# Attention, mixture of experts and FFN on one core: eight w1 loads issued by ScalarE in place of SyncE

## The chip, the cores and the metric

The kernel runs on one core of a Trainium2 chip. The metric is the device time of one execution in microseconds, as the median of several runs. All data are float32.

## The reference

Three stages follow each other. The first is a recurrent attention with a decaying state, per batch (4), head (8) and time step (768), head dimension 48. The second is a soft mixture of 8 experts over the 3072 x 384 result, with w1 of 8 x 384 x 1024 and w2 of 8 x 1024 x 384. The third is an FFN with an ELU.

```python
for t in range(S):
    kt, vt, rt = (k[:, :, t], v[:, :, t], r[:, :, t])
    cur = np.einsum('bhd,bhe->bhde', u[None] * kt, vt)
    y[:, :, t] = np.einsum('bhd,bhde->bhe', rt, state + cur)
    state = w[None, :, :, None] * state + np.einsum('bhd,bhe->bhde', kt, vt)
...
d = softmax(logits, 0); slot_input = (d.T @ x).reshape(E, 4, D)     # logits = x @ phi
for e in range(E):
    h = np.maximum(slot_input[e] @ w1[e], 0.0)
    slot_out[e] = h @ w2[e]
x = softmax(logits, 1) @ slot_out
...
h = x @ w_in
g = np.where(h > 0.0, h, np.exp(np.minimum(h, 0.0)) - 1.0)
return g @ w_out
```

The softmax lines are shortened here; the rest is the reference's.

## The kernel before

The sequence is cut into 6 chunks of 128 steps. A chunk has 4 units, one per batch; unit `un` is chunk `un // 4`, batch `un % 4`. Two units are half a chunk (`g` is 0 or 1). Each engine has its own list of instructions, written out by hand, and the lists meet at semaphores.

For a unit, TensorE turns k and r (line 603), GpSimd scales k (`k_to_nat`, line 529) and multiplies k by u and by r (`products`, lines 538 and 540), VectorE sums these products to `bonus` (line 1028), and ScalarE writes the diagonals of the scores from `bonus` (line 1283). TensorE makes the scores (line 643), VectorE puts them in under a mask (line 1041), TensorE multiplies them by v (line 686). ScalarE copies the result to `y_T` (line 1289) and the turned k to `k_pair` (line 1277). VectorE copies the turned r to `r_pair` (line 1035). GpSimd and ScalarE work two units ahead of the result: in unit `un` they treat the bonus and the diagonals of `un + 2`.

ScalarE's list for a unit is: copy of y_T of `un` (waits for `y_done`), copy of k_pair of `un + 2` (waits for TensorE's turn of k), eight diagonals of `un + 2` (wait for `bonus`).

The loads come one chunk ahead. SyncE's list (`load_chunk`, line 405) has, for each half, three groups of DMAs: v, behind a wait until the unit before this half is done (`y_done`, line 411), then k and r of the next chunk, behind waits for the buffers of k_raw and r_raw. Each of v, k and r is three DMAs (lines 376 to 378) with rows of 48 floats, 192 bytes. For chunks 1 to 4 a DMA of w1 follows (line 421, issued in line 402): two thirds of one expert's w1, 128 rows of 8 KB, 1 MB. The remaining thirds are issued at the start and in the last chunk. w1 is needed only by the expert stage (line 826), which waits for all of it. It has its own place in memory, so none of its loads waits for anything.

ScalarE issues DMAs too: k and v of the first half and u at the start, and two small moves of G at 170 us. Behind the attention follow the experts (lines 826 to 855), with w2 loaded by SyncE as buffers come free, and the FFN (lines 911 to 980).

Of the kernel before, what the change touches and what calls it, by code (L numbers as in the profile page):

```python
# [29 lines left out]
def wait_for(eng, sem, value):  # L30

    if isinstance(value, int) and value <= 0:
        return
    eng.wait_ge(sem, value)


def attention_moe_ffn_kernel(nc, r, k, v, w, u, phi, w1, w2, w_in, w_out, out):
# [3 lines left out]
    E = w1.shape[0]  # L41
# [8 lines left out]
    KD = DM // P  # L50
# [9 lines left out]
    with ExitStack() as ctx:  # L60
# [6 lines left out]
        def place(name, shape, dt):  # L67
            n = 4
            for s in shape[1:]:
                n *= s  # L70
            t = nc.alloc_sbuf_tensor_at(name, shape, dt, offset=cursor[0])
            cursor[0] += (n + 31) // 32 * 32
            return t
# [53 lines left out]
        w1_sb = place("w1_sb", [P, E * KD, F1], F32)  # L127
# [96 lines left out]
        def sem(name):  # L224
            return ctx.enter_context(nc.semaphore(name))
# [10 lines left out]
        w1_loaded = sem("w1_loaded")  # L236
# [97 lines left out]
        w1_dram = w1.rearrange("e (p c) f -> e p c f", p=P)  # L334
# [14 lines left out]
        def move_G(eng, n, j):  # L349
            eng.dma_start(G_T[j * GW:(j + 1) * GW, n * BANK:(n + 1) * BANK].bitcast(F32),  # L350
                          G_parts[(n - 1) * GW:n * GW, j % 2, :].bitcast(F32)).then_inc(G_moved[n], 16)
# [5 lines left out]
        def chunks(eng, body):  # L357

            body(0, True, False)
            with eng.Fori(1, CHUNKS - 1) as c:  # L360
                body(c, False, False)
            body(CHUNKS - 1, False, True)

        def attention(body):

            for c in range(CHUNKS):
                body(c, c == 0, c == CHUNKS - 1)
# [4 lines left out]
        def load(eng, out, x, c, g, loaded):  # L372

            bs, t0 = slice(2 * g, 2 * g + 2), c * P
            even, odd = (x[rev, bs].rearrange("b t i d -> t b i d") for rev in range(2))
            eng.dma_start(out[:, 0, bs, :, 0:D], even[t0:t0 + P]).then_inc(loaded[g], 16)  # L376
            eng.dma_start(out[0:HP, 1, bs, :, 0:D], odd[t0 + HP:t0 + P]).then_inc(loaded[g], 16)  # L377
            eng.dma_start(out[HP:P, 1, bs, :, 0:D], odd[t0:t0 + HP]).then_inc(loaded[g], 16)  # L378


        w_halves = [(slice(two * HP, two * HP + HP),
                     wcol[two * HP:two * HP + HP, :].rearrange("p (e two rev) -> p two rev e", two=2, rev=2)[:, two])
# [5 lines left out]
        @block.sync  # L388
        def _(sp):
            def load_r(c, g):  # L390
                load(sp, r_raw, r_dram, c, g, r_loaded)

            def load_k(c, g):
                load(sp, k_raw, k_dram, c, g, k_loaded)

            def load_v(c, g):
                load(sp, v_sb, v_dram, c, g, v_loaded)

            def load_w1(experts, thirds):

                for e in experts:
                    sp.dma_start(w1_sb[:, e * KD + thirds.start:e * KD + thirds.stop, :], w1_dram[e][:, thirds, :]
                                 ).then_inc(w1_loaded, 16)

            def load_chunk(c, first, last):


                for g in range(2):
                    un = c * B + 2 * g
                    if un > 0 and not (last and g == 1):  # L410
                        sp.wait_ge(y_done, un)
                        load_v(c + g, 1 - g)
                    if not last:
                        sp.wait_ge(bonus_ready, un + 2)
                        sp.wait_ge(k_scaled, un + 2)
                        sp.wait_ge(k_turned, un + 2)
                        load_k(c + 1, g)
                        sp.wait_ge(r_turned, un + 2)
                        load_r(c + 1, g)
                    if not first and not last:  # L420
                        load_w1([2 * (c - 1) + g], slice(0, 2))
                    if last and g == 0:
                        load_w1(range(2, E), slice(2, KD))

            sp.wait_ge(cleared, 1)
            for half in range(2):
                sp.dma_start(wcol[half * HP:half * HP + D, :], w_cols, allow_slow_non_contiguous=True
                             ).then_inc(w_loaded, 16)
            load_r(0, 0)
            load_k(0, 1)  # L430
            load_r(0, 1)
            load_v(0, 1)
            load_w1(range(2), slice(2, KD))
            sp.wait_ge(cleared, 3)
            for half in range(2):
                for two in range(2):
                    sp.dma_start(phi_sb[half * HP:half * HP + D, 2 * two:2 * two + 2], phi_rows[half, two]
                                 ).then_inc(phi_loaded, 16)
            attention(load_chunk)

            def load_w2(e):
                sp.dma_start(w2_sb[e][:, :, :], w2_dram[e]).then_inc(w2_loaded[e], 16)


            sp.wait_ge(bonus_ready, UNITS)
            sp.wait_ge(r_turned, UNITS)
            load_w2(0)
            sp.wait_ge(kv_done, UNITS - B)
            sp.wait_ge(k_turned, UNITS)
            sp.wait_ge(A_done, UNITS)  # L450
            load_w2(1)
            sp.wait_ge(y_done, UNITS)
            load_w2(2)
            sp.wait_ge(x_used, 1)
            load_w2(3)
            sp.wait_ge(x_used, 2)
            load_w2(4)
            sp.wait_ge(h_done, 1)
            load_w2(5)
            load_w2(6)  # L460
            sp.wait_ge(h_done, 2)
            load_w2(7)
            for n, cols in enumerate((slice(0, BANK), slice(BANK, F2))):
                sp.dma_start(w_in_sb[:, :, cols], w_in_dram[:, :, cols]).then_inc(w_in_loaded[n], 16)
            sp.wait_ge(so_done, 1)
            for n in range(W_OUT_PIECES):
                part = slice(n * KF2 // W_OUT_PIECES, (n + 1) * KF2 // W_OUT_PIECES)
                sp.dma_start(w_out_raw[:, part, :], w_out_dram[:, part, :]).then_inc(w_out_loaded[n], 16)

            sp.wait_ge(G_parts_ready, 2)
            for n in range(1, F2 // BANK):
                for j in range(2 if n == 1 else GROUPS):
                    move_G(sp, n, j)

            def store_group(i, first, last):
                for b in range(B):
                    sp.wait_ge(out_ready, i * B + b + 1)
                    sp.dma_start(out_dram[b, bass.ds(i * P, P)], out_sb[:, b]).then_inc(stored[b], 16)  # L480

            chunks(sp, store_group)
            for b in range(B):
                sp.wait_ge(stored[b], 16 * CHUNKS)
# [788 lines left out]
        def _(act):  # L1273
# [5 lines left out]
            def diagonals(un, i, two):  # L1279
                act.wait_ge(bonus_ready, un + 1)  # L1280
                wait_for(act, y_done, un - 1)
                for h in range(two, H, 2):
                    m = act.activation(scores[:, i, h, :], ident if h < H // 2 else ident_swap, ACT.Copy,  # L1283
                                       scale=bonus[:, i, h:h + 1])
                m.then_inc(diag_done, 1)

            def y_to_sbuf(un, b):
                act.wait_ge(y_done, un + 1)
                act.copy(y_T[:, :, b * P:(b + 1) * P].rearrange("p (two q) t -> p two q t", two=2),
                         ps_y[:, :, 0:2 * P].rearrange("p two (q t) -> p two q t", q=2)).then_inc(yT_ready, 1)  # L1290
# [21 lines left out]
            def attend_chunk(c, first, last):  # L1312
                for b in range(B):
                    un, i = c * B + b, b % 2
                    if not (last and b == B - 1):
                        y_to_sbuf(un, b)
                    if last and b == 1:
                        early_exponentials()
                    if last and b == 2:
                        exponentials_to_sbuf()  # L1320
                    if not (last and b >= 2):
                        k_to_sbuf(un + 2)
                        diagonals(un + 2, i, 0)
                        diagonals(un + 2, i, 1)

            def early_exponentials():
                act.wait_ge(top_ready, 1)
                act.wait_ge(lT_kept, EARLY_CHUNKS)
                act.activation(logits_T[:, 0:EARLY_CHUNKS, :], logits_T[:, 0:EARLY_CHUNKS, :], ACT.Exp,
                               bias=neg_top[:, 0:1]).then_inc(exp_T_ready, 1)  # L1330
# [133 lines left out]
```

## Time and profile before

| what | us |
|---|---|
| median of 3 runs | 396.96 |
| the three runs | 396.96, 393.19, 398.29 |
| the profiled execution | 397.75 |
| its span, first to last instruction | 396.0 |

The profile shows one execution. Times in its rows are microseconds from the start of the span. A row of the timeline gives start, duration, engine, line, operation, what is written from what, and how many instructions are merged in it; in brackets stands how long the engine was idle before, and what ended the wait. An engine with a q behind its name (SPq, ACTq) is its queue of DMA issues; the duration there is that of the issue, not of the transfer. PE is TensorE, DVE VectorE, ACT ScalarE, POOL GpSimd, SP SyncE. In the trace the name w_sb stands for w1_sb.

### The profile page before, as it was taken

The numbers are of one execution on the slowest core, as the hardware profiler recorded it, in microseconds if no ns is written. First come the engines' busy times: TensorE is split into PE (matmuls) and PEld (weight loads), VectorE is DVE, ScalarE is ACT, GpSimd is POOL, SyncE is SP. The second block draws the span as 40 slices with busy tenths as digits, with TensorE's granted clock in tenths as the row PEclk, the third lists the DMA queues.
The fourth block names the chain that finished last, engine by engine and source line by source line (L and its number), as shares of the span: only waits on it lengthen the run. The fifth ranks groups of instructions, "written<-read, shape, count | busy, mean of one in ns | idle before, by whom it ended". The sixth has DMA issues, their size and how long they took to land.

```text
span 396.0 us, 11438 instructions
## 1 busy us (share of the span) xinstructions
PE 376.7 (95%) x4373; PEld 335.6 (85%) x4373; DVE 267.1 (67%) x513; ACT 219.8 (55%) x498; POOL 106.1 (27%) x136
## 2 busy tenths in 40 slices
PE   5988999999968999999999999999999999999997
PEld 3877889898856454389999999999999999999996
DVE  3787778886754730499966776677766776677671
ACT  2686778787773121478664446444654465455541
POOL 5887778777750000256400000000000000000000
PEclk9899999999998999999999999999999999999999
DMA  9978899998999989940001002000200020002002
GB/s 171 227 136 164 211 230 233 240 248 208 257 354 424 413 318 398 402 109 2 0 30 52 2 0 79 0 0 0 79 0 0 0 79 0 0 0 81 1 2 79
DMA packets 87280, 51.80 MB, mean 131 GB/s; under 512 B 77776, under 2 KB 83024, under 8 KB 85200
## 3 DMA queue, kind: packets, MB, share of 16 engines
q1 hardware_dynamic: 82816, 50.26, 42.9%
q10 hardware_dynamic: 4432, 1.11, 1.4%
q8 instruction: 19, 0.31, 0.3%
q14 instruction: 13, 0.11, 0.1%
HBM read 45.86 MB, written 4.72 MB: 128 GB/s over the span
## 4 chain that ended last, share of the span: by engine, by line
PE 78%; SPq 8%; DMA 4%; POOL 3%; issue 3%; DVE 3%; ACT 0%; POOLq 0%; DVEq 0%
PE psum L976 17%; PE psum L978 17%; PE psum L977 16%; PE psum L911 6%; DMA r_raw<-in_r_dram 4%; SPq L376 3%; PE psum L846 3%; PE psum L603 3%; PE psum L826 3%; SPq L377 2%; PE psum L643 2%; PE psum L686 2%; SPq L378 2%; POOL k_raw L540 2%; PE psum L656 1%
## 5 line engine op out<-in xcount | busy, mean ns | idle before, releaser
L978 PE MATMUL psum<-w_out_hi,elu_lo 128*128 128x384 f32 x372 | 125.8, 338 | 0.0
L976 PE MATMUL psum<-w_out_hi,elu_hi 128*128 128x384 f32 x372 | 125.7, 338 | 0.0
L977 PE MATMUL psum<-w_out_lo,elu_hi 128*128 128x384 f32 x372 | 125.3, 337 | 0.0
L1403 ACT ACTIVATE exp_h<-psum 128x512 f32<-128x512 f32 x96 | 57.6, 600 | 97.6 <-PE psum L911 97.4
L1249 DVE SCALAR_TENSOR_TENSOR elu<-psum,neg_part 128x512 f32<-128x512 f32 x96 | 66.3, 690 | 57.0 <-ACT neg_part L1390 57.0
L977 PEld LDWEIGHTS psum<-w_out_lo,elu_hi 128*128 128x128 f32 x372 | 69.8, 188 | 3.9
L976 PEld LDWEIGHTS psum<-w_out_hi,elu_hi 128*128 128x128 f32 x372 | 70.4, 189 | 0.0
L978 PEld LDWEIGHTS psum<-w_out_hi,elu_lo 128*128 128x128 f32 x372 | 69.9, 188 | 0.0
L1241 DVE TENSOR_TENSOR elu_lo<-elu,elu_hi 128x512 fp32r<-128x512 f32 x96 | 67.0, 698 | 0.6
L1283 ACT ACTIVATE scores<-ident_wide,bonus 128x128 f32<-128x128 f32 x192 | 58.8, 390 | 6.0 <-DVE bonus L1028 5.8
L1390 ACT ACTIVATE neg_part<-exp_h 128x512 f32<-128x512 f32 x96 | 60.1, 627 | 1.7 <-DVE elu L1249 1.3
L1041 DVE COPY_PREDICATED scores<-mask,psum 128x512 f32<-128x512 uint32 x48 | 33.2, 736 | 18.9 <-PE psum L643 17.8
L1262 DVE CAST elu_hi<-elu 128x512 fp32r<-128x512 f32 x96 | 43.2, 450 | 0.6
L911 PE MATMUL psum<-c_T,G_T 128*128 (+1 forms) x96 | 37.5, 396 | 0.2 <-DVE G_T L1228 0.2
L686 PE MATMUL psum<-scores,v_sb 64*64 64x128 f32 (+1 forms) x768 | 26.3, 247 | 2.3 <-issue 1.9
L643 PE MATMUL psum<-r_pair,k_pair 48*64 48x128 f32 (+1 forms) x768 | 21.2, 245 | 6.6 <-DVE r_pair L1035 3.6
L584 POOL TENSOR_TENSOR w_out_lo<-w_out_raw,w_out_hi 128x384 fp32r<-128x384 f32 x16 | 17.6, 1104 | 32.4 <-ACT w_out_hi L1385 32.4
L529 POOL TENSOR_TENSOR k_nat<-k_raw,k_table 128x384 f32<-128x384 f32 x23 | 23.2, 1008 | 9.4 <-PE psum L667 7.0
L686 PEld LDWEIGHTS psum<-scores,v_sb 64*64 64x64 f32 x768 | 22.9, 135 | 3.3 <-issue 3.3
L538 POOL TENSOR_TENSOR k_raw<-k_raw,u_row 128x384 f32<-128x384 f32 x22 | 22.2, 1007 | 11.2 <-DMA r_raw<-in_r_dram 9.2
L643 PEld LDWEIGHTS psum<-r_pair,k_pair 48*64 48x64 f32 x768 | 18.7, 133 | 7.5 <-issue 7.4
L540 POOL TENSOR_TENSOR k_raw<-k_raw,r_raw 128x384 f32<-128x384 f32 x22 | 22.1, 1006 | 1.7
(156 smaller groups left out, 409.4 us busy)
## 6 DMA issues: line engine op xcount, KB each, us to landing
w<-in_moe_w_dram SPq DMA_DIRECT2D x8, 1536.0 KB, 9.7
w_sb<-in_moe_w_dram SPq DMA_DIRECT2D x8, 1024.0 KB, 5.9
out_dram<-out_sb SPq DMA_DIRECT2D x24, 192.0 KB, 1.9
w_sb<-in_moe_w_dram SPq DMA_DIRECT2D x8, 512.0 KB, 6.4
w_out_raw<-in_moe_w_out_dram SPq DMA_DIRECT2D x4, 768.0 KB, 15.9
r_raw<-in_r_dram SPq DMA_DIRECT2D x12, 192.0 KB, 3.2
r_raw<-in_r_dram SPq DMA_DIRECT2D x24, 96.0 KB, 3.6
w_in_sb<-in_moe_w_in_dram SPq DMA_DIRECT2D x1, 2304.0 KB, 17.2
```

What stands on the lines that cost most here:

```text
L643: m = pe.matmul(ps_A[two][e0:e0 + HP, a, cols], k_pair[rows, i, a, e0:e0 + HP], r_pair[rows, i, a, cols], start=True, stop=True, skip_grou ...
L686: m = pe.matmul(ps_y[e * HP:e * HP + HP, two, q * P + cols.start:q * P + P], v_sb[rows, q, b, 2 * e + two, :], scores[rows, i, h, cols], s ...
L911: pe.matmul(banks[4 + f % RING][:, :], G_T[:, f * P:(f + 1) * P], c_T[:, bass.ds(i * BANK, BANK)], start=True, stop=True).then_inc(ffn_don ...
L976: pe.matmul(acc, hi, w_out_hi[:, f, :], start=(f == 0), stop=False)
L977: pe.matmul(acc, hi, w_out_lo[:, f, :], start=False, stop=False)
L978: m = pe.matmul(acc, lo, w_out_hi[:, f, :], start=False, stop=(f == KF2 - 1))
L1241: dve.tensor_tensor(elu_lo[:, f % RING, :], elu[:, f % 2, :], elu_hi[:, f % RING, :].bitcast(F32), ALU.subtract).then_inc(lo_done, 1)
L1249: dve.scalar_tensor_tensor(out=elu[:, f % 2, :], in0=banks[4 + f % RING][:, :], scalar=0.0, in1=neg_part[:, f % 2, :], op0=ALU.max, op1=AL ...
L1262: dve.tensor_copy(elu_hi[:, f % RING, :], elu[:, f % 2, :]).then_inc(hi_done, 1)
L1283: m = act.activation(scores[:, i, h, :], ident if h < H // 2 else ident_swap, ACT.Copy, scale=bonus[:, i, h:h + 1])
L1390: act.activation(neg_part[:, f % 2, :], exp_h[:, f % 2, :], ACT.Relu, bias=1.0, scale=-1.0).then_inc(neg_ready, 1)
L1403: act.activation(exp_h[:, f % 2, :], banks[4 + f % RING][:, :], ACT.Exp).then_inc(exp_done, 1)
```

## The change

`load_w1` becomes a helper that takes the engine. The eight pieces of chunks 1 to 4 leave SyncE's list. ScalarE issues each of them at the end of its unit 0 (first piece of a chunk) and of its unit 2 (second piece), behind the diagonals. The pieces at the start and in the last chunk stay on SyncE. What is loaded, and to where, is the same.

```diff
+        def load_w1(eng, experts, thirds):
+
+            for e in experts:
+                eng.dma_start(w1_sb[:, e * KD + thirds.start:e * KD + thirds.stop, :], w1_dram[e][:, thirds, :]
+                              ).then_inc(w1_loaded, 16)
...
-            def load_w1(experts, thirds):
-
-                for e in experts:
-                    sp.dma_start(w1_sb[:, e * KD + thirds.start:e * KD + thirds.stop, :], w1_dram[e][:, thirds, :]
-                                 ).then_inc(w1_loaded, 16)
...
-                    if not first and not last:
-                        load_w1([2 * (c - 1) + g], slice(0, 2))
                     if last and g == 0:
-                        load_w1(range(2, E), slice(2, KD))
+                        load_w1(sp, range(2, E), slice(2, KD))
...
-            load_w1(range(2), slice(2, KD))
+            load_w1(sp, range(2), slice(2, KD))
...
                         k_to_sbuf(un + 2)
                         diagonals(un + 2, i, 0)
                         diagonals(un + 2, i, 1)
+                    if not first and not last and b % 2 == 0:
+                        load_w1(act, [2 * (c - 1) + b // 2], slice(0, 2))
```

On SyncE's queue, the end of the first half of chunk 1 and the v load of the next half, before:

```order
L376 DMA r_raw<-in_r_dram 128x8x48
L377 DMA r_raw<-in_r_dram 64x8x48
L378 DMA r_raw<-in_r_dram 64x8x48
L402 DMA w_sb<-in_moe_w_dram 128x2048
L376 DMA v_sb<-in_v_dram 128x8x48
L377 DMA v_sb<-in_v_dram 64x8x48
L378 DMA v_sb<-in_v_dram 64x8x48
```

The same place on SyncE's queue with the change:

```order
L376 DMA r_raw<-in_r_dram 128x8x48
L377 DMA r_raw<-in_r_dram 64x8x48
L378 DMA r_raw<-in_r_dram 64x8x48
L376 DMA v_sb<-in_v_dram 128x8x48
L377 DMA v_sb<-in_v_dram 64x8x48
L378 DMA v_sb<-in_v_dram 64x8x48
```

The w1 DMA between r and v has gone, here and in seven more halves.

On ScalarE, two units of a chunk from 1 to 4, before:

```order
L1289 COPY y_T<-psum 128x4x128
L1277 COPY k_pair<-psum 128x512
L1283 ACTIVATE scores<-ident_wide,bonus 128x128 x8
L1289 COPY y_T<-psum 128x4x128
L1277 COPY k_pair<-psum 128x512
L1283 ACTIVATE scores<-ident_wide,bonus 128x128 x8
```

The same with the change, where these lines have numbers lower by two (1287 is y_T, 1275 k_pair, 1281 the diagonals):

```order
L1287 COPY y_T<-psum 128x4x128
L1275 COPY k_pair<-psum 128x512
L1281 ACTIVATE scores<-ident_wide,bonus 128x128 x8
L383 DMA w_sb<-in_moe_w_dram 128x2048
L1287 COPY y_T<-psum 128x4x128
L1275 COPY k_pair<-psum 128x512
L1281 ACTIVATE scores<-ident_wide,bonus 128x128 x8
```

The w1 DMA stands behind the diagonals of unit 0 or 2, ahead of the copy of y_T of unit 1 or 3.

## Rows read from the trace of the kernel before

**Rows 1.** The page: busy time of the engines, and DMA in 40 slices (tenths)

```profile
PE 376.7 (95%) x4373; PEld 335.6 (85%) x4373; DVE 267.1 (67%) x513; ACT 219.8 (55%) x498; POOL 106.1 (27%) x136
...
DMA  9978899998999989940001002000200020002002
```

**Rows 2.** The chain of waits: by engine, then two pieces (start, us, what)

```profile
PE 78%; SPq 8%; DMA 4%; POOL 3%; issue 3%; DVE 3%; ACT 0%; POOLq 0%; DVEq 0%
...
67.87 0.63 SPq L402
...
134.77 10.48 PE psum L826 x96
```

**Rows 3.** The timeline of SyncE's queue, 67 to 107 us

```profile
67.87 0.63 SPq L402 DMA_DIRECT2D w_sb<-in_moe_w_dram  x1
68.54 0.43 SPq L376 DMA_DIRECT2D v_sb<-in_v_dram  x1
...
71.06 2.41 SPq L376 DMA_DIRECT2D k_raw<-in_k_dram  x1
...
86.79 0.43 SPq L376 DMA_DIRECT2D v_sb<-in_v_dram  x1
...
97.35 0.43 SPq L376 DMA_DIRECT2D v_sb<-in_v_dram  x1
...
106.40 0.43 SPq L376 DMA_DIRECT2D v_sb<-in_v_dram  x1
```

**Rows 4.** Windows of 1 us: length, busy engines, PE clock, DMA share, GB/s last

```profile
72.00:73.00 1.00, 1.00 (x52) 0.93 (x46) 0.79 (x2) 0.10 (x1) 0.92 (x2) 1.00 0.95 384
73.00:74.00 1.00, 1.00 (x22) 0.95 (x23) 1.00 (x2) 0.59 (x1) 1.00 (x2) 1.00 1.23 249
...
140.00:141.00 1.00, 1.00 (x16) 0.37 (x12) 1.00 (x2) 0.60 (x1) 0.00 (x0) 1.00 0.03 12
```

**Rows 5.** The timeline of ScalarE: every second copy of y_T, 60 to 105 us

```profile
60.02 0.59 ACT L1289 COPY y_T<-psum 128x512 f32<-128x512 f32 x1 [0.17 <-PE psum L686]
...
67.83 0.56 ACT L1289 COPY y_T<-psum 128x512 f32<-128x512 f32 x1
...
77.21 0.59 ACT L1289 COPY y_T<-psum 128x512 f32<-128x512 f32 x1 [0.17 <-PE psum L686]
...
85.02 0.56 ACT L1289 COPY y_T<-psum 128x512 f32<-128x512 f32 x1
...
94.99 0.59 ACT L1289 COPY y_T<-psum 128x512 f32<-128x512 f32 x1 [0.33 <-PE psum L686]
...
104.48 0.56 ACT L1289 COPY y_T<-psum 128x512 f32<-128x512 f32 x1
```

**Rows 6.** The timeline of GpSimd: products that waited for r, 71 to 110 us

```profile
71.45 1.01 POOL L538 TENSOR_TENSOR k_raw<-k_raw,u_row 128x384 f32<-128x384 f32 x1 [1.70 <-DMA r_raw<-in_r_dram]
...
89.50 1.00 POOL L538 TENSOR_TENSOR k_raw<-k_raw,u_row 128x384 f32<-128x384 f32 x1 [1.76 <-DMA r_raw<-in_r_dram]
...
109.45 1.01 POOL L538 TENSOR_TENSOR k_raw<-k_raw,u_row 128x384 f32<-128x384 f32 x1 [2.07 <-DMA r_raw<-in_r_dram]
```

**Rows 7.** The timeline of TensorE, 112 to 121 us

```profile
112.87 0.90 PE L643 MATMUL psum<-r_pair,k_pair 48*64 48x128 f32 x32 [1.31 <-DVE r_pair L1035]
...
119.97 0.70 PE L643 MATMUL psum<-r_pair,k_pair 48*64 48x128 f32 x23 [2.97 <-issue]
```

**Rows 8.** The timeline of ScalarE, 63 to 65 us and 170 to 172 us

```profile
63.93 0.56 ACT L1289 COPY y_T<-psum 128x512 f32<-128x512 f32 x1
64.96 0.59 ACT L1277 COPY k_pair<-psum 128x512 f32<-128x512 f32 x1 [0.47 <-PE psum L603]
...
170.03 1.52 ACTq L350 DMA_DIRECT2D G_T<-G_parts  x2
171.60 0.51 ACT L1385 CAST w_out_hi<-w_out_raw 128x384 fp32r<-128x384 f32 x1 [1.67 <-issue]
```

**Rows 9.** DMA issues by line: count, KB each, median us from issue to landing

```profile
r_raw<-in_r_dram SPq DMA_DIRECT2D x24, 96.0 KB, 3.6
```

## The prediction

> **What bounds the kernel now.** I read the page first. TensorE is busy for 95% of the span, and the DMA engines are seven to nine tenths busy in the first 17 of 40 slices, up to some 168 us, and nearly idle from the nineteenth on [rows 1]. So there are two stretches: up to some 168 us data have to arrive, behind it TensorE works alone through the FFN. The change touches the first, inside the attention (up to 125 us). The chain of waits says what binds there: 78% of the whole chain is TensorE, but 8% is SyncE's queue issuing DMAs, and a w1 issue (line 402) is itself a link, at 67.87 us [rows 2].
>
> SyncE's own timeline says why. In a half chunk (two units) it issues v, k, r (three DMAs each) and one w1 piece; from the w1 issue at 67.87 to the next at 68.54 is 0.67 us. One issue in each half is much longer: the first of k, at 71.06, takes 2.41 us [rows 3]. The one-microsecond windows show what happens then: at 72 us the DMA engines move 384 GB/s, which is the w1 piece of 1 MB with its long rows, and at 73 us they are back at the 249 GB/s of the short rows of r, k and v [rows 4]. A piece of 1.05 MB at 384 GB/s takes 2.7 us, and SyncE stands while it drains. I read that as its queue being full.
>
> A half of SyncE's list is then 10 x 0.67 = 6.7 us plus 2.41 - 0.63 = 1.8 us of standing, 8.5 us and more where the standing is longer. What does the computation need for a half? ScalarE's copies of y_T (line 1289) mark the end of a unit. The second half of chunk 2 takes 67.83 - 60.02 = 7.81 us, the first of chunk 3 77.21 - 67.83 = 9.38, the second 85.02 - 77.21 = 7.81 again [rows 5]. That is 8.6 on average, hardly more than SyncE's list. So SyncE falls behind: its v load waits for the unit whose y_T copy starts at 67.83, 85.02, 94.99 and 104.48 us [rows 5], and it is issued at 68.54, 86.79, 97.35 and 106.40 [rows 3]. The lag grows from 0.7 to 1.8, 2.4 and 1.9 us.
>
> What follows is seen at GpSimd: its product (line 538) waits for r by DMA, 1.70 us at 71.45, 1.76 at 89.50 and 2.07 at 109.45 [rows 6]. The first of these cost TensorE nothing, since the half before it and the second half of chunk 3 last the same 7.81 us. The later ones do cost: the first half of chunk 4 lasts 94.99 - 85.02 = 9.97 us (0.59 over 9.38), the second 104.48 - 94.99 = 9.49 (1.68 over 7.81) [rows 5]. In the last chunk TensorE stands 1.31 us for r_pair at 112.87 [rows 7].
>
> **The change, part by part.**
>
> Removed from SyncE: eight issues at 0.63 us and the gaps to the next, 0.67 us per half (67.87 to 68.54 [rows 3]). A half of its list falls to 8.5 - 0.67 = 7.8 us if the long issue stays, less than the mean of 8.6 us that the computation needs. SyncE then goes back to waiting for TensorE, and the lag of 0.7 to 2.4 us goes. r lands earlier by 0.7 us in the first halves and by 2 to 3 us at the end of chunk 4. GpSimd's waits of 1.76 and 2.07 us shrink below the 1.70 us that was free. The gain is what these waits cost TensorE: 0.59 + 1.68 + 1.31 = 3.58 us. What is late next is TensorE's own work and the loop of y_T, k_pair and diagonals on ScalarE.
>
> Could the long k issue go as well? The same bytes drain through the same engines, so I keep it. If it went, it would only add to SyncE's wait for TensorE.
>
> Added to ScalarE: eight issues behind the diagonals of units 0 and 2 of a chunk. The nearest rows are its two issues at 170.03, 1.52 us together, so 0.76 each, with 1.67 us of ScalarE idle behind them, 0.84 each [rows 8]. Behind the issue stand the copy of y_T (TensorE turns it for x), the copy of k_pair, and the next diagonals. ScalarE has little room there: at 63.93 the copy of y_T follows the diagonals at once, then it waits 0.47 us for TensorE before k_pair at 64.96, and the diagonals fill the time to 67.83 [rows 5, 8]. An issue of 0.8 us makes y_T late by up to 0.8 us, and k_pair by 0.8 - 0.47 = 0.33. TensorE does two transposes of k and r first, so y_T has over half a microsecond of cover. From below the cost is 0, from above 8 x 0.33 = 2.6 us. I take 0.6, near the lower end, because behind a unit of the first half ScalarE has more room.
>
> The w1 data move from behind r in one queue to a second queue. ScalarE issues them at the end of its diagonals, at 67.9 us for the piece that SyncE issues at 67.87, so the burst comes at nearly the same moment. It may start while the last of r is still queued. A burst is at most 2.7 us [rows 4], r takes 3.6 us from issue to landing [rows 9], and most of r has moved when the burst begins. So r loses 0 to 2.7 us per half, and 0.5 is my value. In the first chunks that stays within the free 1.70 us plus the 0.7 that SyncE gives back; I cost it at nothing. If that cover were gone, it is the second rival.
>
> Everything behind the attention moves along with it. w2 and w_in are issued when buffers come free, and the DMA engines have a hole there (12 GB/s in the microsecond from 140 us [rows 4]), so an earlier expert stage finds its data. TensorE's stop of 2.97 us at 119.97, with nothing waited for that the profile shows [rows 7], I leave as it is. It falls in a time of full DMA and could become shorter or longer; the whole 2.97 belongs to the lower end.
>
> Sum: -3.58 + 0.6 = -3.0 us. The profiled execution took 397.75 us (span 396.0), so it would be 394.8. The median of the three runs is 396.96, 0.8 below the profiled one, so I predict 396.96 - 3.0 = 394.0 us. The three runs spread over 5 us (393.19 to 398.29).
>
> The Trainium skill (DMA: Bandwidth & Descriptors, "Issuing engines are not separate DMA queues") speaks against this: DMAs from SyncE and ScalarE run on the same 16 engines, and spreading them saves only the sequencer's issue time, usually small beside the DMA. By that rule the change would be worth nothing. The trace agrees that the engines are shared and full, but shows that issue time is what SyncE lacks here.
>
> **The rivals.**
>
> *Nothing comes of it: the DMA engines set the pace.* For it: they are seven to nine tenths busy through the whole attention [rows 1], and the change moves no byte less. Then r lands when it landed, whoever issues w1. Against it: at 73 us short rows move at 249 GB/s. A half's r, k and v are 1.18 MB, 4.7 us at that rate, and with 2.7 us for w1 that is 7.4 us of 8.6. This gives 396.96, or 397.5 with ScalarE's 0.6; say 397.2.
>
> *The w1 burst overtakes r.* In one queue r goes first; from two queues they mix, and r lands up to 2.7 us later in every half. GpSimd's wait at 71.45 would be 1.70 + 2.7 - 0.7 = 3.7 us, and it would cost in all seven halves from chunk 1 on. At the mean of the two excesses of chunk 4, (0.59 + 1.68) / 2 = 1.14, this is 8.0 us against the 3.6 paid now: +4.4, so 401.4 us. For it: GpSimd already waits for r at 71.45. Against it: the burst starts about when r is through.
>
> The skill's same page ("Queues, rings and completion order") says that an engine takes its queues in turn, packet by packet. By this rule the long rows of w1 would go in between the short rows of r, which is this rival; no row here shows two queues under load.
>
> *ScalarE is held in its issue.* SyncE's issue at 71.06 takes 2.41 us while data back up [rows 3]. If ScalarE's did too, it decides from about 0.47 + 0.76 = 1.2 us on: at 2.41 us each, y_T and k_pair are late by 2.41 - 0.47 = 1.94, eight times, 15.5 us, less 3.6 regained: +11.9, so 408.9 us, slower than before. For it: both queues feed the same engines. Against it: ScalarE's queue holds one DMA in 8 us, and its two issues at 170 us were short.
>
> **How the numbers follow.** Forecast (gain of 1.5 to 6.5 us) 0.50; nothing 0.28; r overtaken 0.14; ScalarE held 0.08. The lower end is -3.58 - 2.97 = -6.55, 390.4, rounded to 390. The upper end takes in the second rival with 401.5. Two per cent, about what a measurement of this kernel can tell from no change, are 7.9 us. Faster by that needs more than all the waits named: 0.03. Slower by that is the last rival, 0.08. The rest is 0.89.
>
> **What would show it.** Right: SyncE's v issues start within 0.2 us of the y_T copies through chunk 4; GpSimd's waits for r sum to under 4 us in the attention; the halves of chunk 4 last 9.4 and 7.8 us; ScalarE's w1 issues take 0.6 to 0.9 us; the expert stage (line 826, now at 134.77 [rows 2]) starts near 131.8. Wrong: w1 issues on ScalarE over 1.2 us, r landing in over 5 us, or halves of over 9.4 and 7.8 us already in chunks 1 to 3.

## The result and the profile after

The change made the kernel slower. Its median is 401.99 us in 6 runs (397.67 to 403.66), against 397.62 us for the kernel before in 6 runs beside it. The ratio is 1.0155, 95% interval 1.0097 to 1.0214. A second measurement of the same kernel, the first experiment below, gave 1.0202 (1.0132 to 1.0273). The ratio is of the runs outside the chip's slower state and is not the quotient of the two medians, which is 1.011; both say slower. The prediction was 394.0 us with a range up to 401.5, so both the sign and the range were wrong.

The profiled execution of the change is the fastest of its six, 397.67 us with a span of 395.9, so its end says little. What it shows on the way is plain. The page's DMA queues (packets, MB, share of 16 engines), first ScalarE's queue before, then both with the change, and the issues (count, KB each, median us from issue to landing), which answer to [rows 9]:

```profile
q10 hardware_dynamic: 4432, 1.11, 1.4%
```

```profile
q1 hardware_dynamic: 81664, 41.87, 36.7%
q10 hardware_dynamic: 5584, 9.50, 7.4%
...
w_sb<-in_moe_w_dram ACTq DMA_DIRECT2D x8, 1024.0 KB, 5.8
...
r_raw<-in_r_dram SPq DMA_DIRECT2D x24, 96.0 KB, 4.2
```

The 8 MB went over to ScalarE's queue (q10, 9.50 MB instead of 1.11), and r now lands 4.2 us after its issue where it took 3.6. The waits of the engines (us in total, times, longest) say who stood for that. First the kernel before, then the change:

```profile
POOL k_raw L538 <- DMA r_raw<-in_r_dram: 9.2, 8, 2.1
```

```profile
POOL k_raw L536 <- DMA r_raw<-in_r_dram: 14.4, 7, 3.1
```

(The line of the change counts from 30 to 134 us, that of before the whole run; over the whole run the change has 15.5 us.) GpSimd waits 6.3 us more for r. The timelines of ScalarE and of SyncE's queue in the same execution show where the w1 piece falls:

```profile
66.76 0.40 ACT L1281 ACTIVATE scores<-ident_wide,bonus 128x128 f32<-128x128 f32 x1 [1.03 <-DVE bonus L1026]
66.94 0.34 ACTq L383 DMA_DIRECT2D w_sb<-in_moe_w_dram  x1
67.07 2.14 ACT L1281 ACTIVATE scores<-ident_wide,bonus 128x128 f32<-128x128 f32 x7
69.12 0.56 ACT L1287 COPY y_T<-psum 128x512 f32<-128x512 f32 x1
```

```profile
65.16 0.62 SPq L376 DMA_DIRECT2D r_raw<-in_r_dram  x1
...
66.89 0.63 SPq L378 DMA_DIRECT2D r_raw<-in_r_dram  x1
68.85 0.38 SPq L376 DMA_DIRECT2D v_sb<-in_v_dram  x1
```

Two things are to be seen. The piece is issued while the first of the eight diagonals runs, not behind the eighth: ScalarE's queue of issues runs ahead of the engine, and no gap opens between the diagonals. And SyncE issues v at 68.85, just before the copy of y_T at 69.12: its lag [rows 3, 5] is gone, as forecast. But the piece leaves ScalarE at 66.94, and the last of r leaves SyncE at 66.89 to 67.52.

The price, in the timeline of GpSimd of this execution, in four halves one after the other:

```profile
54.71 1.01 POOL L536 TENSOR_TENSOR k_raw<-k_raw,u_row 128x384 f32<-128x384 f32 x1 [3.09 <-DMA r_raw<-in_r_dram]
64.04 1.01 POOL L536 TENSOR_TENSOR k_raw<-k_raw,u_row 128x384 f32<-128x384 f32 x1 [1.98 <-DMA r_raw<-in_r_dram]
73.05 1.01 POOL L536 TENSOR_TENSOR k_raw<-k_raw,u_row 128x384 f32<-128x384 f32 x1 [1.65 <-DMA r_raw<-in_r_dram]
83.31 1.00 POOL L536 TENSOR_TENSOR k_raw<-k_raw,u_row 128x384 f32<-128x384 f32 x1 [2.90 <-DMA r_raw<-in_r_dram]
```

The same halves before (the third is the 1.70 us at 71.45 in [rows 6]):

```profile
52.74 1.01 POOL L538 TENSOR_TENSOR k_raw<-k_raw,u_row 128x384 f32<-128x384 f32 x1 [0.19 <-DMA r_raw<-in_r_dram]
61.84 1.01 POOL L538 TENSOR_TENSOR k_raw<-k_raw,u_row 128x384 f32<-128x384 f32 x1 [0.21 <-DMA r_raw<-in_r_dram]
...
79.63 1.01 POOL L538 TENSOR_TENSOR k_raw<-k_raw,u_row 128x384 f32<-128x384 f32 x1 [0.79 <-DMA r_raw<-in_r_dram]
```

As a measure of the attention I take from each trace the five halves from the copy of y_T of unit 9 to that of unit 19. Before, that is 104.48 - 60.02 = 44.46 us [rows 5]. In this execution it is 106.87 - 60.19 = 46.68. It got the 2.2 us back in the last chunk: the last copy of y_T starts at 124.98 us, before it was 125.49. TensorE's stop without a recorded cause was 2.15 us there instead of 2.97 [rows 7], which is 0.8 us of it. For the rest no cause is shown, and it did not come again in the second profile of the same kernel.

### The profile page after: what moved, and what is told of

It is laid out like the page before. It is cut to its first block, busy times and chain, and to the rows that moved or that the text cites. A ratio compares the mean times of both kernels' runs of the same rounds, so it can differ in the third digit from the quotient of the medians.

```text
span 395.9 us, 11438 instructions
## 1 busy us (share of the span) xinstructions
PE 376.8 (95%) x4373; PEld 335.2 (85%) x4373; DVE 266.6 (67%) x513; ACT 219.9 (56%) x498; POOL 105.6 (27%) x136
## 4 chain that ended last, share of the span: by engine, by line
PE 75%; SPq 9%; DMA 6%; POOL 3%; DVE 3%; issue 2%; ACT 0%; POOLq 0%; DVEq 0%
PE psum L974 17%; PE psum L976 17%; PE psum L975 16%; DMA r_raw<-in_r_dram 6%; PE psum L909 5%; SPq L377 3%; SPq L378 3%; PE psum L844 3%; PE psum L824 3%; SPq L376 2%; PE psum L641 2%; PE psum L684 2%; PE psum L601 2%; PE psum L654 1%; POOL k_raw L536 1%
## 5 line engine op out<-in xcount | busy, mean ns | idle before, releaser
L536 POOL TENSOR_TENSOR k_raw<-k_raw,u_row 128x384 f32<-128x384 f32 x22 | 22.2, 1008 | 17.5 <-DMA r_raw<-in_r_dram 15.5
## 6 DMA issues: line engine op xcount, KB each, us to landing
w_out_raw<-in_moe_w_out_dram SPq DMA_DIRECT2D x4, 768.0 KB, 16.1
```

## The experiments

Theory A: the w1 piece overtakes r, since ScalarE issues it while r is still queued or being issued. Its rival, theory C: ScalarE's issue, or a second queue under load as such, costs time. Theory B is chance, theory D that SyncE's issue time was never the limit.

All results together. "Attention" is unit 9 to 19 in the one profiled execution, "r wait" GpSimd's total wait for r in it. Each ratio is to the kernel before in the same series of runs. The three kernels marked with a star leave out the pieces' data.

| kernel | ratio to before (95%) | attention, us | r wait, us |
|---|---|---|---|
| before | 1 | 44.46 | 9.2 |
| the change | 1.0155 (1.0097 to 1.0214) | 46.68 | 15.5 |
| the change, again | 1.0202 (1.0132 to 1.0273) | 50.72 | 18.6 |
| ScalarE, units 1 and 3 | 1.0147 (1.0067 to 1.0226) | 51.39 | 11.5 |
| SyncE, ahead of r | 1.0132 (1.007 to 1.0193) | 47.04 | 15.8 |
| slivers on ScalarE | 1.0063 (1.0025 to 1.01) | 45.87 | 10.4 |
| ScalarE, behind diagonals | 1.0209 (1.0152 to 1.0266) | 46.94 | 11.9 |
| no pieces * | 0.9888 (0.9825 to 0.9952) | 42.09 | 1.1 |
| SyncE's issue only * | 0.9862 (0.9797 to 0.9926) | 42.10 | 1.2 |
| ScalarE, smaller pieces | 1.0044 (1.0009 to 1.0079) | 44.41 | 10.5 |
| ScalarE, behind r's issue | 1.0074 (1.0036 to 1.0113) | 48.58 | 16.1 |
| ScalarE's issue only * | 0.9843 (0.9794 to 0.9892) | 42.10 | 0.6 |
| SyncE, chunks 0 to 3 | 1.0072 (1.0033 to 1.0111) | 43.93 | 9.9 |
| SyncE, one half earlier | 0.9986 (0.9953 to 1.0018) | 43.77 | 10.4 |

**The change once more.** No edit.

> The changed kernel once more, for a second profile and a second ratio. Theory A (ScalarE's w1 burst overtakes r, so that r lands 3 us later): ratio to before 1.005 to 1.02, and r's longest landings again near 7 us against 4 to 5 before. Theory B (only the spread of the runs, no effect): ratio within 0.5% of 1.

Measured 404.43 us, ratio 1.0202. Theory B falls. This profile has a span of 403.1 us and is nearer to the median, so I read it in detail. The issues of r's smaller DMAs, then ScalarE, SyncE and GpSimd around one half:

```profile
r_raw<-in_r_dram SPq DMA_DIRECT2D x24, 96.0 KB, 6.1
```

```profile
78.28 0.35 ACTq L383 DMA_DIRECT2D w_sb<-in_moe_w_dram  x1
78.41 2.14 ACT L1281 ACTIVATE scores<-ident_wide,bonus 128x128 f32<-128x128 f32 x7
80.88 0.59 ACT L1287 COPY y_T<-psum 128x512 f32<-128x512 f32 x1 [0.33 <-PE psum L684]
```

```profile
78.02 0.64 SPq L378 DMA_DIRECT2D r_raw<-in_r_dram  x1
80.87 0.37 SPq L376 DMA_DIRECT2D v_sb<-in_v_dram  x1
...
81.93 3.17 SPq L378 DMA_DIRECT2D v_sb<-in_v_dram  x1
```

```profile
75.40 1.00 POOL L536 TENSOR_TENSOR k_raw<-k_raw,u_row 128x384 f32<-128x384 f32 x1 [2.91 <-DMA r_raw<-in_r_dram]
85.57 1.01 POOL L536 TENSOR_TENSOR k_raw<-k_raw,u_row 128x384 f32<-128x384 f32 x1 [2.83 <-DMA r_raw<-in_r_dram]
96.09 1.01 POOL L536 TENSOR_TENSOR k_raw<-k_raw,u_row 128x384 f32<-128x384 f32 x1 [3.15 <-DMA r_raw<-in_r_dram]
```

w1 leaves at 78.28, inside r's last issue (78.02 to 78.66). SyncE is on time (v at 80.87, y_T at 80.88). Then r is there only at 85.57, 6.9 us behind the end of its last issue. In the kernel before, r's last issue ends at 67.83, just ahead of the w1 issue at 67.87 [rows 3], and GpSimd goes on at 71.45 [rows 6], 3.6 us later. The median landing of r's smaller DMAs went from 3.6 [rows 9] to 6.1 us, and the attention from 44.46 to 50.72. TensorE pays it in stops of 1.44, 1.50 and 1.69 us. The first hangs on r through VectorE: `bonus` waits for GpSimd's product, and `state_sum`, which TensorE waits for, stands behind `bonus` in VectorE's list. VectorE, then TensorE:

```profile
77.52 0.55 DVE L1026 TENSOR_REDUCE bonus<-k_raw 128x8 f32<-128x384 f32 x1 [1.20 <-POOL k_raw L538]
78.13 0.35 DVE L1098 TENSOR_TENSOR state_sum<-state,psum 128x192 f32<-128x192 f32 x1
```

```profile
78.55 0.33 PE L707 MATMUL psum<-ident_wide,logits_now 128*128 128x128 f32 x1 [1.44 <-DVE state_sum L1098]
89.09 0.90 PE L641 MATMUL psum<-r_pair,k_pair 48*64 48x128 f32 x32 [1.50 <-DVE r_pair L1033]
...
99.23 0.33 PE L707 MATMUL psum<-ident_wide,logits_now 128*128 128x128 f32 x1 [1.69 <-DVE state_sum L1098]
```

The last copy of y_T starts 6.95 us later than before (132.44 against 125.49), and 50.72 - 44.46 = 6.3 us of that arise in the five halves.

**The same position in one queue.** SyncE issues the piece between k and r; ScalarE issues nothing.

```diff
                         load_k(c + 1, g)
+                        if not first:
+                            load_w1([2 * (c - 1) + g], slice(0, 2))
                         sp.wait_ge(r_turned, un + 2)
                         load_r(c + 1, g)
-                    if not first and not last:
-                        load_w1([2 * (c - 1) + g], slice(0, 2))
```

> The kernel before, with the w1 piece issued by SyncE between k and r instead of behind r. ScalarE issues nothing. Theory A: r again lands some 2.7 us later or more behind the piece, GpSimd waits for it, ratio 1.01 to 1.03. Theory C: no slower than before, since ScalarE and the second queue are not used, ratio 1.0.

Measured 1.0132, within theory A's range, with neither ScalarE nor a second queue involved. GpSimd's waits are near the change's:

```profile
83.63 1.01 POOL L538 TENSOR_TENSOR k_raw<-k_raw,u_row 128x384 f32<-128x384 f32 x1 [2.82 <-DMA r_raw<-in_r_dram]
93.50 1.01 POOL L538 TENSOR_TENSOR k_raw<-k_raw,u_row 128x384 f32<-128x384 f32 x1 [2.52 <-DMA r_raw<-in_r_dram]
```

So a w1 piece ahead of r is enough for a loss of this size.

**Nothing, an issue, a burst.** Three kernels leave out the pieces' data: the expert stage reads the one loaded third of each w1 in place of all three. In the first there is no issue at all; in the others SyncE or ScalarE issues 128 rows of 64 bytes where it issued the piece. The edit of the second:

```diff
-                        load_w1([2 * (c - 1) + g], slice(0, 2))
+                        e = 2 * (c - 1) + g
+                        sp.dma_start(w1_sb[:, e * KD:e * KD + 1, 0:16], w1_dram[e][:, 0:1, 0:16]).then_inc(w1_loaded, 16)
...
-                                      w1_sb[:, e * KD + c, n * BANK:(n + 1) * BANK],
+                                      w1_sb[:, e * KD + 2, n * BANK:(n + 1) * BANK],
```

> The kernel before without the eight pieces: they are not loaded at all, and the expert stage reads the third that is loaded in their place. Neither burst nor issue is left. Both theories: attention free of waits for r, some 4 us less and more, ratio 0.98 to 0.99. It sets the most that moving the pieces could give.

> As the kernel without the pieces, but SyncE issues in each place a DMA of the same 128 rows with 64 bytes each: the issue without the burst. If SyncE's issue time binds (the prediction's first term), ratio 0.99 to 1.0, about 2 to 3 us over the kernel without pieces. If only the burst binds (theory A in its strong form), the same as without pieces within 0.3%.

> The changed kernel without the pieces' data: ScalarE issues 128 rows of 64 bytes in each place, the expert stage reads the loaded third. Its issue without the burst. If ScalarE's issue costs (rival three): over 393.5 us and waits behind the issues; if not: as the kernel without pieces, 0.985 to 0.99.

Measured 392.87, 392.22 and 392.04 us, ratios 0.9888, 0.9862 and 0.9843. The three attentions are equal to 0.01 us: 42.09, 42.10 and 42.10. Without the burst, neither SyncE's issue nor ScalarE's costs anything. With the burst behind r on SyncE, the burst and its issue together cost 44.46 - 42.09 = 2.4 us in these five halves, and the whole kernel is 1.1 to 1.6% slower than these three. The third of them has the change's lists and issues and lacks only the data, so neither ScalarE's issue nor the new order of the lists explains the loss. This is the run that the prediction had needed. In the kernel where SyncE only issues:

```profile
82.67 0.62 SPq L422 DMA_DIRECT2D w_sb<-in_moe_w_dram  x1
84.47 0.37 SPq L376 DMA_DIRECT2D v_sb<-in_v_dram  x1
84.88 0.60 SPq L377 DMA_DIRECT2D v_sb<-in_v_dram  x1
85.53 0.64 SPq L378 DMA_DIRECT2D v_sb<-in_v_dram  x1
86.27 0.56 SPq L376 DMA_DIRECT2D k_raw<-in_k_dram  x1
```

The w1 issue still takes 0.62 us, SyncE then waits 1.2 us for TensorE, and the long k issue of [rows 3] is gone: 0.56 us instead of 2.41. There is no lag either: v is issued at 84.47, the copy of y_T starts at 84.51. So the issue alone makes no lag; it takes the standing behind the burst as well.

**A sliver on ScalarE, the rest on SyncE.** Each w1 row is cut, 64 of 4096 bytes on ScalarE.

> The kernel before, with 64 of the 4096 bytes of each w1 row issued by ScalarE where the change issues the piece, and the rest by SyncE as before: ScalarE pays its issue, the burst stays where it was and SyncE saves nothing. Theory A: ratio 1.0 within 0.5%. Theory C: if ScalarE's issue costs, ratio 1.01 or more, with idle time of ScalarE behind each issue.

Measured 1.0063 (1.0025 to 1.01): more than theory A gave, less than C. ScalarE's issues took 0.37 to 0.40 us with no gap behind them. But the cut also doubles the rows of SyncE's piece, 256 rows of 4032 bytes instead of 128 of 8192. The kernel with ScalarE's issue alone settles what this one could not: the issue is free.

**Half a half later.** ScalarE issues in units 1 and 3 (`b % 2 == 1`).

> The w1 pieces still on ScalarE, but behind the diagonals' start in units 1 and 3, half a half later, when r of the half has landed. Theory A: r lands in under 4.5 us, GpSimd's waits for r in the attention fall from 14 us to under 6, ratio 0.985 to 1.0. Theory C (ScalarE's issue or the second queue as such costs time): as slow as the changed kernel, 1.01 to 1.02. Theory D (SyncE's issue time was never the limit): ratio 1.0.

Measured 1.0147, within theory C's range, but the trace shows another reason than C's. r's waits fell only to 11.5 us; now v and k are late as well:

```profile
68.92 0.67 PE L665 MATMUL psum<-v_sb,k_nat 128*48 128x48 f32 x16 [1.17 <-DMA v_sb<-in_v_dram]
88.81 0.56 PE L665 MATMUL psum<-v_sb,k_nat 128*48 128x48 f32 x16 [1.30 <-DMA v_sb<-in_v_dram]
```

```profile
90.14 1.01 POOL L527 TENSOR_TENSOR k_nat<-k_raw,k_table 128x384 f32<-128x384 f32 x1 [1.16 <-DMA k_raw<-in_k_dram]
95.87 1.00 POOL L536 TENSOR_TENSOR k_raw<-k_raw,u_row 128x384 f32<-128x384 f32 x1 [4.71 <-DMA r_raw<-in_r_dram]
```

SyncE stands while this burst drains, issues r later, and then meets the next piece with it. Theory A as I wrote it (only r can be hurt) was too narrow.

**Behind the diagonals.** ScalarE waits for its own diagonals first, which is where the prediction had seen the issue.

```diff
                     if not first and not last and b % 2 == 0:
+                        act.wait_ge(diag_done, 2 * un + 6)
                         load_w1(act, [2 * (c - 1) + b // 2], slice(0, 2))
```

> The changed kernel, with ScalarE waiting for its own eight diagonals before it issues the piece, so that the burst starts some 2 us later, at the moment the prediction had assumed: just behind the last issue of r. Theory A (the burst overtakes r because ScalarE issues it while r is still being issued): r's landing returns to about 3.5 us, GpSimd's waits for r fall from 18 us to 8 to 11, ratio 0.99 to 1.005. Theory C (a second queue under load is what costs, wherever it starts): ratio 1.01 to 1.02.

Measured 1.0209, outside theory A's range. It is nearest to theory C's 1.01 to 1.02. The trace splits the halves in two kinds. Where the piece left ScalarE over a microsecond behind r's last issue, GpSimd did not wait for r. In the two halves where it left ahead of its end (70.21 against 70.74, and 109.06 against 110.33), it waited longest. In one half it left 0.4 us behind the end (100.98 against 100.55), and GpSimd waited 0.36 us:

```profile
77.03 1.00 POOL L536 TENSOR_TENSOR k_raw<-k_raw,u_row 128x384 f32<-128x384 f32 x1 [4.96 <-DMA r_raw<-in_r_dram]
103.10 1.00 POOL L536 TENSOR_TENSOR k_raw<-k_raw,u_row 128x384 f32<-128x384 f32 x1 [0.36 <-DMA r_raw<-in_r_dram]
117.34 1.00 POOL L536 TENSOR_TENSOR k_raw<-k_raw,u_row 128x384 f32<-128x384 f32 x1 [5.48 <-DMA r_raw<-in_r_dram]
```

Besides, TensorE stopped 3.25 us, until 47.38, with nothing recorded that it waited for, and in four halves ScalarE stood idle for 0.41 to 0.47 us ahead of the copy of y_T, held by its own diagonals. The last copy of y_T is 5.8 us later than before: 2.5 us of that had arisen by unit 9, 2.5 arise in the five halves and 0.8 behind them. So r's lateness is only a part of what this kernel loses. Nothing ties ScalarE's list to SyncE's, so now the one, now the other is first.

**Behind r's issue.** SyncE sets a mark behind the last issue of r, and ScalarE waits for it.

```diff
                         load_r(c + 1, g)
+                    if not first and not last:
+                        sp.nop(nofuse=True).then_inc(r_issued, 1)
...
                     if not first and not last and b % 2 == 0:
+                        act.wait_ge(r_issued, 2 * (c - 1) + b // 2 + 1)
                         load_w1(act, [2 * (c - 1) + b // 2], slice(0, 2))
```

> The changed kernel, with ScalarE waiting for a mark that SyncE sets right behind the last issue of r, so that the w1 piece of the half is never issued before r. Theory A (the order in time of r and the burst decides, not the queue): no wait of GpSimd for r over 2.5 us in chunks 1 to 4, ratio 0.99 to 1.007. Theory C (the second queue under load costs): 1.01 to 1.02. ScalarE may stand for SyncE for up to 1 us in a half where SyncE lags; that would show as a wait before y_T and is at most 0.5% in all.

Measured 1.0074 (1.0036 to 1.0113), a little over theory A's range, less than the change's 1.0155 and 1.0202. The profiled execution, 403.68 us, is the slowest of its nine (median 400.69), so its attention of 48.58 us overstates the kernel. A wait of over 2.5 us should not have been there, and was. SyncE, ScalarE and GpSimd in one half:

```profile
69.79 0.64 SPq L379 DMA_DIRECT2D r_raw<-in_r_dram  x1
```

```profile
70.51 0.33 ACTq L384 DMA_DIRECT2D w_sb<-in_moe_w_dram  x1
```

```profile
66.90 1.00 POOL L539 TENSOR_TENSOR k_raw<-k_raw,u_row 128x384 f32<-128x384 f32 x1 [4.31 <-DMA r_raw<-in_r_dram]
76.52 1.00 POOL L539 TENSOR_TENSOR k_raw<-k_raw,u_row 128x384 f32<-128x384 f32 x1 [2.28 <-DMA r_raw<-in_r_dram]
```

w1 leaves behind r, at 70.51 against 70.43, and r is there only at 76.52, 6.1 us later. In the kernel before w1 also leaves right behind r (67.87 [rows 3]), and r is there 3.6 us later. What differs between the two is the queue. The halves with a piece, taken together, bear this out. This is the time from issue to landing of the last of r's three DMAs in each, read from the kept traces:

| piece of w1 against the end of r's last issue | halves | landing, us |
|---|---|---|
| no piece | 8 of "no pieces" | 2.9 to 4.0 |
| 0.04 us behind, same queue | 8 of before | 3.0 to 4.7 |
| ahead, same queue | 8 of "SyncE, ahead of r" | 5.2 to 6.7 |
| ahead, ScalarE's queue | 6 of the change, 7 of the change again, 2 of "behind diagonals" | 6.1 to 7.7 |
| 0.07 to 0.08 us behind, ScalarE's queue | 7 of "behind r's issue" | 3.7, 4.0, and five of 6.3 to 7.4 |
| 0.4 us or more behind, ScalarE's queue | the other 10 of these four kernels | 3.0 to 4.8 |

The windows of 1 us (DMA share and GB/s last) show the burst ahead of r's landing at 76.52:

```profile
72.00:73.00 1.00, 1.00 (x20) 0.94 (x18) 1.00 (x3) 0.52 (x2) 1.00 (x2) 1.00 1.04 193
73.00:74.00 1.00, 1.00 (x13) 0.83 (x15) 0.93 (x3) 0.90 (x3) 1.00 (x2) 1.00 0.97 388
74.00:75.00 1.00, 1.00 (x36) 0.80 (x37) 0.80 (x2) 1.00 (x4) 0.24 (x1) 1.00 0.96 387
```

So both count: the time of the issue (ahead of r, right behind it, or 0.4 us and more behind it), and the queue, since in one queue a piece 0.04 us behind r left its landing at 4.7 us at most. The Trainium skill (DMA: Bandwidth & Descriptors, "Queues, rings and completion order") says that an engine takes its queues in turn; this trace fits it, r's rest being held up by a piece issued after it.

**Smaller pieces.** Two of 512 KB in place of one of 1 MB, one per unit on ScalarE.

> The changed kernel with each piece cut into two of 512 KB, one per unit on ScalarE: 16 issues, bursts of 1.35 us, twice as often. Theory A: r is overtaken by half as much, ratio 1.0 to 1.01. Theory C (a second queue costs): more issues on it, no better than the change, 1.015 to 1.025.

Measured 1.0044 (1.0009 to 1.0079), in theory A's range and outside C's, with 16 issues on the second queue in place of 8.

**Other places on SyncE.** The pieces behind r, in chunks 0 to 3; and in the first half of chunk 0 and the halves from chunk 1 to the first of chunk 4.

> The kernel before, SyncE issuing the pieces behind r in chunks 0 to 3 instead of 1 to 4. If what the bursts cost is a lag of SyncE's list that adds up from chunk 2 on and is paid at the end of the attention, the last two chunks without bursts pay none: ratio 0.99 to 0.998. If each burst has its price where it stands: ratio 1.0.

> The kernel before, with SyncE issuing the eight pieces behind r in the first half of chunk 0 and in the halves from chunk 1 to the first of chunk 4: none in the second half of chunk 0, where TensorE enters its loop, and none in the last half that loads. If the cost at the end of the attention is the lag that has added up, GpSimd's last wait for r goes and the ratio is 0.992 to 0.998; if the loop's entry is held by the earlier burst or each burst has its price anywhere, 1.0 to 1.005.

Measured 1.0072 (1.0033 to 1.0111) and 0.9986 (0.9953 to 1.0018): the first is above both of its forecasts, the second lies between its two and settles neither. In both the attention between units 9 and 19 is a little shorter (43.93 and 43.77), but TensorE had stopped ahead of them, for 3.85 us until 40.08 in the first and 2.91 us until 49.10 in the second, with nothing recorded. Neither is shown to beat the kernel before, and no version here that loads all of w1 is.

## Why the prediction was wrong

- The step "the gain is what these waits cost TensorE", 3.58 us for taking 0.67 us per half off SyncE, failed. Its first half came true: the lag went (v at 80.87 against y_T at 80.88). But r did not land 0.7 to 3 us earlier. It landed later, and GpSimd's waits for it grew from 9.2 to 15.5 and 18.6 us.
- The price of the waits in chunk 4, 0.59 + 1.68 = 2.27 us, was about right: without the pieces the five halves are 2.37 us shorter. But it was put down to the wrong cause. With SyncE's issues alone the attention is 42.10 us, without them 42.09. SyncE lagged only where the issue and the standing of 1.8 us behind the burst, which I kept as a constant, came together. What 0.67 us less of it would bring with the burst still behind r in one queue, no run shows.
- The rule of the Trainium skill that I set against the forecast (DMA: Bandwidth & Descriptors, "Issuing engines are not separate DMA queues": spreading saves only issue time, usually small) was right, and my reading of the trace against it was wrong: the issues by themselves are worth 0 here.
- "ScalarE issues them at the end of its diagonals, at 67.9 us" failed. The issue runs ahead of the engine: 66.94 us in the first profile, 2 us before the end of the diagonals, beside r's last issue. I had read ScalarE's list as if a DMA took its turn behind the running instructions.
- "r loses 0 to 2.7 us per half, and 0.5 is my value", costed at nothing, is the term that turned the sign. The median landing of r's smaller DMAs went from 3.6 to 4.2 us in the first profile and 6.1 in the second. The last DMA of r landed in 6.1 to 7.7 us wherever the piece was ahead of it, against 3.0 to 4.7 before, so some 3 us later, at my upper end of 2.7 and beyond it. The cover that I counted on, 1.70 + 0.7 us, does not hold that.
- "I take 0.6" for ScalarE (0.76 us per issue) was too high: an issue takes 0.33 to 0.37 us in both profiles of the change and costs 0 without the burst. The third rival, ScalarE held in its issue, did not occur in any run.
- The second rival, r overtaken, is what happened. It gave 401.4 us for a measured 401.99. It had a chance of 0.14 because I took the burst to start when r is through. Its arithmetic (1.14 us in each of seven halves) was rough, and its agreement is in good part luck: in the first profile the five halves grew by 2.2 us, in the second by 6.3.

What stays open: how the change's loss divides between r's lateness and TensorE's stops without a recorded cause, since these vary between executions (2.15 and 3.79 us for the late one in the two profiles of the change); where those stops come from; and what fraction of the loss behind the diagonals each of the causes named there has.

## What to carry to other kernels

Before a DMA is moved to another queue to save issue time, measure the issue alone: the same issue with a few bytes per row, or none. Here the order in one queue worked as a priority: the large transfer right behind the urgent small ones left them on time, and from a second queue, ahead of them or right behind, it made them 3 us late. A DMA in ScalarE's list was issued when its waits allowed, 2 us before the instructions listed ahead of it had run, so its place in the list did not tell its time: read it in the trace of a first run.

## What the runs showed of the hardware that was not expected

- ScalarE issues a DMA in 0.34 us while its diagonals run on without a gap, where the two issues at 170 us left it idle 1.67 us [rows 8].
- A burst on ScalarE's queue makes SyncE stand too: its third v issue took 3.17 us at 81.93, though no w1 piece was in its own queue.
- A 1 MB piece issued 0.07 to 0.08 us behind r's last DMA on the other queue made that DMA land in 6.3 to 7.4 us in five of seven halves; on the same queue, 0.04 us behind, it landed in 3.0 to 4.7 us in all eight.
- TensorE stopped with nothing recorded that it waited for, for 3.85, 3.25 and 2.91 us before 50 us and 3.79 us near 127 us, each in a single profile of a kernel with the pieces. In the kernels without them the early stop was 1.10 to 1.65 us and the late one 1.60 to 1.87. The late one does not follow the pieces alone: with slivers it was 1.05 us. The cause is open.
